# Attention, routed experts and a dense layer in one kernel: POOL's sums for the first dense block ahead of a scatter, and first loads and weight splits moved later

**Trace summary.** The page is one execution under the profiler, slowest core; times in us unless marked ns, Lnnn a source line. Parts: engine busy times, 40 slices in busy tenths (PEclk is TensorE's granted clock), DMA queues, the critical chain, the costliest instruction groups (busy, mean ns, idle before and its releaser), DMA issues.

```text
span 1958.1 us, 35480 instructions
## 1 busy us (share of the span) xinstructions
PE 1898.7 (97%) x13064; PEld 1725.6 (88%) x13065; DVE 996.8 (51%) x1920; ACT 818.8 (42%) x1719; POOL 518.0 (26%) x507
## 2 busy tenths in 40 slices
PE   7999889999999999999999989999999999999999
PEld 6888778898999999999989978999999999999998
DVE  4888733313213131321313157766666777777665
ACT  5888613323223231322323245444444444444444
POOL 2155442221222111222112142222223222222222
PEclk9999889999999999999999999999999999999999
DMA  9788524322213131221314121000011000000000
GB/s 235 180 180 175 133 59 140 123 72 88 91 46 139 43 129 43 94 88 48 134 43 138 58 72 55 32 32 32 32 49 48 32 32 32 32 32 32 32 32 22
DMA packets 94360, 152.22 MB, mean 78 GB/s; under 512 B 18912, under 2 KB 62048, under 8 KB 91488
## 3 DMA queue, kind: packets, MB, share of 16 engines
q1 hardware_dynamic: 70304, 100.24, 16.4%
q0 software_dynamic: 24000, 51.26, 9.6%
HBM read 110.54 MB, written 40.40 MB: 77 GB/s over the span
## 4 chain that ended last, share of the span: by engine, by line
PE 86%; DVE 4%; issue 4%; DMA 3%; POOL 2%; ACT 1%; ACTq 0%; DVEq 0%; SPq 0%; POOLq 0%; another core or an unknown queue 0%
PE banks L841 14%; PE banks L840 14%; PE banks L839 14%; PE banks L830 13%; PE banks L832 13%; PE banks L831 13%; PE banks L820 3%; DMA slot_row<-row_w,slot_w 2%; POOL slot_row L540 1%; PE banks L728 1%; PE banks L705 1%; DVE mx L1242 0%; DVE x_sb L1252 0%; POOL k_raw L501 0%; DVE w_lo L1398 0%
## 5 line engine op out<-in xcount | busy, mean ns | idle before, releaser
L830 PE MATMUL banks<-x_hi,w_hi 128*128 128x256 f32 x2304 | 639.0, 277 | 7.0 <-DVE x_lo L1417 4.0
L832 PE MATMUL banks<-x_hi,w_lo 128*128 128x256 f32 x2304 | 638.6, 277 | 4.1 <-issue 4.1
L831 PE MATMUL banks<-x_lo,w_hi 128*128 128x256 f32 x2304 | 638.7, 277 | 2.6 <-issue 2.6
L839 PE MATMUL banks<-w_hi,h_hi 128*128 128x512 f32 x1184 | 468.9, 396 | 5.5 <-DVE h_lo L1499 3.0
L841 PE MATMUL banks<-w_hi,h_lo 128*128 128x512 f32 x1184 | 467.2, 395 | 0.0
L840 PE MATMUL banks<-w_lo,h_hi 128*128 128x512 f32 x1184 | 464.4, 392 | 0.0
L830 PEld LDWEIGHTS banks<-x_hi,w_hi 128*128 128x128 f32 x2304 | 434.8, 189 | 10.3 <-DVE x_lo L1417 4.7
L831 PEld LDWEIGHTS banks<-x_lo,w_hi 128*128 128x128 f32 x2304 | 434.8, 189 | 5.7 <-issue 3.2
L832 PEld LDWEIGHTS banks<-x_hi,w_lo 128*128 128x128 f32 x2304 | 434.8, 189 | 4.7 <-issue 4.7
L668 POOL TENSOR_SCALAR large<-u_sq 128x512 uint8<-128x512 f32 x144 | 222.5, 1545 | 569.0 <-ACT u_sq L1150 302.4
L1424 DVE SCALAR_TENSOR_TENSOR h_lo<-banks,h_hi 128x512 fp32r<-128x512 f32 x144 | 99.6, 692 | 377.1 <-ACT h_hi L1079 196.0
(11 more groups left out here) (166 smaller groups left out, 2047.0 us busy)
## 6 DMA issues: line engine op xcount, KB each, us to landing
w_raw<-in_moe_w SPq DMA_DIRECT2D x32, 1024.0 KB
y<-y_rows SPq DMA_DIRECT2D x17, 1024.0 KB, 5.2
q_sb<-in_q SPq DMA_DIRECT2D x32, 288.0 KB
x_rows<-x_sb SPq DMA_DIRECT2D x32, 288.0 KB
out_x<-y_sb SPq DMA_DIRECT2D x36, 256.0 KB, 2.1
k_raw<-in_k SPq DMA_DIRECT2D x16, 288.0 KB
v_raw<-in_v SPq DMA_DIRECT2D x16, 288.0 KB
w_raw<-in_moe_w_in SPq DMA_DIRECT2D x4, 1024.0 KB
```

The source lines that it names most:

```text
L830: pe.matmul(part, hi, x_hi[:, c, :], start=(c == 0), stop=False)
L831: pe.matmul(part, hi, x_lo[:, c, :], start=False, stop=False)
L832: mm = pe.matmul(part, lo, x_hi[:, c, :], start=False, stop=(c == NC - 1))
L839: pe.matmul(p_y[m][:, :], hi, w_hi[par][:, o:o + DM], start=(j == 0), stop=False)
```

**Timings so far.**

| what | value |
| --- | --- |
| median of 3 runs | 1941.0 us (1938.81 to 1941.1) |
| the profiled execution | 1959.74 us, span 1958.1 us |
| TensorE matmul busy | 1898.7 us, 97% of the span |
| VectorE, ScalarE, POOL busy | 51%, 42%, 26% |
| DMA share, 0 to 50 us and 50 to 100 us | 0.97 and 0.77 |
| TensorE busy, 0 to 50 us and 50 to 100 us | 35.44 and 46.23 us |
| granted TensorE clock, 200 to 250 us and 250 to 300 us | 0.83 and 0.90 of full speed |
| read of the first dense block's rows (`y_first`) issued | at 1105.32 us |
| a read of 1 MB of expert outputs, issue to landing | 5.2 us median |

**Task.**

```python
# attention: q, k, v (8, 8, 576, 64); k and v averaged over 8 positions, 72 keys a head
scores = scale * q @ k_p.T;  attn = softmax(scores);  x = attn @ v_p     # -> x (4608, 512)
# routed experts: w1 (8, 512, 1024), w2 (8, 1024, 512)
noisy = x @ w_gate + log1p(exp(x @ w_noise)) * noise                     # (4608, 8)
# top two experts a token, weights from a softmax of the two
out[tokens of e] += weight * (relu(x @ w1[e]) @ w2[e])
# dense layer: w_in (512, 2048), w_out (2048, 512)
h = out @ w_in;  g = h - tanh(h);  result = g @ w_out
```

**Modification.**

- At the seam between experts and dense layer `combine_first` is cut in two. Its sums now stand right after POOL's block loop, before the last two scatters, and use `u_sq[1]` as scratch for `xg`; the part that waits for `xg` to be free and copies the result there (`place_first`) follows. The least number of blocks of the last expert goes from 4 to 5, and the read of `y_first` waits for the same number of blocks as before.
- Seven pieces of the dense layer's second weight, for five, are split before the first dense block, and so four, for six, after it.
- The noise is loaded after batch 0's loads, the first expert's two first weight chunks after those of batch 1 and batch 2, for all before batch 0. Their eight pieces are split two a batch in batches 2 to 5, for eight in batch 1.
- POOL's fill of the row table, its zero rows and its row numbers (write, wait, read) are issued at the end of its work for batch 0, not ahead of it.

```diff
-    MINB, MINB_LAST = 3, 4
+    MINB, MINB_LAST = 3, 5
-    MAXB = N * 2 // NB + MINB * E + 1 + AHEAD
+    MAXB = N * 2 // NB + MINB * E + 2 + AHEAD
-        SPLIT_FIRST, SPLIT_FROM = 5, 3
+        SPLIT_FIRST, SPLIT_FROM = 7, 3
@@ sync
-            sp.dma_start(noise_sb[:, :, :], noise.rearrange("(b p t) e -> p b (t e)", b=B, t=TT)).then_inc(loads0, 16)
             load_k(1, 0)
             load_v(1, 0)
-            for c in range(2):
-                load_w(c, w_src(0, c))
...
             body(0, ahead=True)
+            sp.dma_start(noise_sb[:, :, :], noise.rearrange("(b p t) e -> p b (t e)", b=B, t=TT)).then_inc(noise_in, 16)
             body(1, ahead=True)
+            load_w(0, w_src(0, 0))
             for b in range(2, B - 2):
                 body(b, ahead=True)
+                if b == 2:
+                    load_w(1, w_src(0, 1))
...
-            sp.wait_ge(y_out, (g0 + MINB_LAST - 1) * 32)
+            sp.wait_ge(y_out, (g0 + MINB_LAST - 2) * 32)
             settle(sp)
             sp.dma_start(y_first, yt_v[:, 0:1, :, :].rearrange("p b m n -> p (b m) n")).then_inc(y_first_in, 16)
@@ gpsimd
             pool.wait_ge(iotas, POOL_IOTAS)
-            (the four DMAs and the wait below stood here, before the loop over b)
             for b in range(B - 1):
...
                 add_keys(b + 1, 1)
                 add_values(b + 1, 1)
+                if b == 0:
+                    pool.dma_start(slot_row..., dump_i...).then_inc(zeroed, 16)
+                    pool.dma_start(x_rows[0:PAD, :], zero_x[:, :]).then_inc(zeroed, 16)
+                    pool.dma_start(row_flat..., row_all[:, :, :]).then_inc(row_flat_out, 16)
+                    pool.wait_ge(row_flat_out, 16)
+                    pool.dma_start(row_w[:, :, :], row_flat...).then_inc(row_w_in, 16)
...
-            def combine_first(g):
+            def combine_first():
 
                 pool.wait_ge(c_w_in, 32)
                 pool.wait_ge(y_first_in, 16)
+                for m in range(SUB):
+                    for i, to in enumerate((xg_b[:, m, :], u_sq[1][:, 0:DM])):
+                        pool.tensor_scalar(to, y_first[:, m, i * DM:(i + 1) * DM], c_w[i][:, m:m + 1], None, ALU.mult
+                                           ).then_inc(comb_first, 1)
+                    pool.wait_ge(comb_first, 3 * m + 2)
+                    pool.tensor_tensor(xg_b[:, m, :], xg_b[:, m, :], u_sq[1][:, 0:DM], ALU.add).then_inc(comb_first, 1)
+                    pool.wait_ge(comb_first, 3 * m + 3)
+
+            def place_first(g):
+
                 pool.wait_ge(t_done, g)
                 settle(pool)
                 for m in range(SUB):
-                    for i, to in enumerate((xg_b, xg)):
-                        pool.tensor_scalar(to[:, m, :], y_first[:, m, i * DM:(i + 1) * DM], c_w[i][:, m:m + 1], None, ALU.mult
-                                           ).then_inc(comb_first, 1)
-                for m in range(SUB):
-                    pool.wait_ge(comb_first, 2 * m + 2)
-                    pool.tensor_tensor(xg_b[:, m, :], xg_b[:, m, :], xg[:, m, :], ALU.add).then_inc(first_ready, 1)
-                for m in range(SUB):
-                    pool.wait_ge(first_ready, m + 1)
                     pool.dma_start(xg[:, m, :], xg_b[:, m, :]).then_inc(x_in, 16)
 
             most, g0, col = most_blocks(E - 1)
+            combine_first()
+            place_first(g0 + most + 2)
             last_rows(g0 + most, col + most * SUB, False)
-            combine_first(g0 + most + 2)
             last_rows(g0 + most + 1, col + most * SUB + SUB, True)
@@ tensor, vector
-                    pe.wait_ge(loads0, 5 * 16)
+                    pe.wait_ge(loads0, 4 * 16)
-                    dve.wait_ge(loads0, 5 * 16)
+                    dve.wait_ge(noise_in, 16)
@@ scalar and vector, in the loop over the heads s of a batch
-                    if isinstance(b, int) and b == 1:
-                        split(0, s, 0)
+                    if 2 <= b < 6 and s % 4 == 3:
+                        split(0, 2 * (b - 2) + s // 4, 0)
```

More of the change, by code:

```diff
@@ L198, in attention_moe_ffn @@
         p_y = [banks[:, 5 + i, :] for i in range(2)]
-        consts, dve_consts, loads0 = sem("consts"), sem("dve_consts"), sem("loads0")
+        consts, dve_consts, loads0, noise_in = sem("consts"), sem("dve_consts"), sem("loads0"), sem("noise_in")
         iotas, casts, late_added, table_read = sem("iotas"), sem("casts"), sem("late_added"), sem("table_read")
@@ L235, in attention_moe_ffn @@
         c_w_in, y_in, comb, comb1 = sem("c_w_in"), sem("y_in"), sem("comb"), sem("comb1")
-        y_first_in, comb_first, first_ready = sem("y_first_in"), sem("comb_first"), sem("first_ready")
+        y_first_in, comb_first = sem("y_first_in"), sem("comb_first")
         sq_ready, poly_ready, inner_ready = sem("sq_ready"), sem("poly_ready"), sem("inner_ready")
@@ L526, in _ @@
             pool.wait_ge(iotas, POOL_IOTAS)
-            pool.dma_start(slot_row.rearrange("(p n) o -> p (n o)", n=COLS), dump_i[:, :, :].rearrange("p b m -> p (b m)")).then_inc(zeroed, 16)
-            pool.dma_start(x_rows[0:PAD, :], zero_x[:, :]).then_inc(zeroed, 16)
             def scatter(b, begin, end):
@@ L541, in scatter @@
                                             row_w[:, b, n:n + 1], None).then_inc(scattered[k % 2], 16)
-            pool.dma_start(row_flat.rearrange("b (p k) -> p b k", k=2 * TT), row_all[:, :, :]).then_inc(row_flat_out, 16)
-            pool.wait_ge(row_flat_out, 16)
-            pool.dma_start(row_w[:, :, :], row_flat.rearrange("b (p n) -> p b n", n=WAY)).then_inc(row_w_in, 16)
             SOME = 5
@@ L555, in _ @@
                 add_values(b + 1, 1)
+                if b == 0:
+                    pool.dma_start(slot_row.rearrange("(p n) o -> p (n o)", n=COLS), dump_i[:, :, :].rearrange("p b m -> p (b m)")).then_inc(zeroed, 16)
+                    pool.dma_start(x_rows[0:PAD, :], zero_x[:, :]).then_inc(zeroed, 16)
+                    pool.dma_start(row_flat.rearrange("b (p k) -> p b k", k=2 * TT), row_all[:, :, :]).then_inc(row_flat_out, 16)
+                    pool.wait_ge(row_flat_out, 16)
+                    pool.dma_start(row_w[:, :, :], row_flat.rearrange("b (p n) -> p b n", n=WAY)).then_inc(row_w_in, 16)
                 if b >= 2:
```

**Predicted.** The prediction took TensorE to bound the kernel at the seam, waiting 6.8 us for POOL's copy. Gains of 6.8 + 0.5 + 1.5 = 8.8 us led to a forecast of 1932.5 us, range 1926.5 to 1937.5 us.

**Effect.** Faster: a run takes 0.60% less time than it did.

The changed kernel took 1930.14 us (median of 8 runs, 1928.41 to 1934.04) against 1940.5 us before (8 runs, 1938.81 to 1945.1): a ratio of 0.9940, with a 95% interval of 0.9928 to 0.9952. Run again on a second occasion, it took 1928.35 us beside 1941.83 us, a ratio of 0.9927 (0.9914 to 0.9940).

A forecast was written before the change was run, and what follows sets the result against it.

The forecast's parts named there:

- 6.8 us for TensorE's wait at the seam between experts and dense layer: Last expert's half block: TensorE's 6.8 us wait for POOL's copy of the first dense block's rows should go whole.
- 0.5 us for the splits around the first dense block: First dense block: later first VectorE work, but two fewer splits left at its end; between 0 and 1 us gained.
- 1.5 us for attention: Attention: 2.4 MB leave the first 50 us and eight splits spread over four batches; 1 to 2 us gained.
- the 1.4 us that was forecast: First dense block: seven splits ahead of it, for five, put its first VectorE work some 1.4 us later.
- no split disappears: Attention: VectorE waited 4.1 us for splits on ScalarE, but all splits remain; gain with the loads 1 to 2 us.
- VectorE waited only 1.2 us for the first loads: Attention's start: DMA engines 97% busy in the first 50 us, yet VectorE waited just 1.2 us for first loads.
- The way to the other side: Attention: first weight chunk lands after ScalarE reaches its split near 86 us, delaying several batches' softmax: 1945 us; slower given 0.05.

**Why the prediction was right, and where its terms were off.**

The forecast was 1932.5 us, with a range of 1926.5 to 1937.5 us. It was made from three gains, 8.8 us together: 6.8 us for TensorE's wait at the seam between experts and dense layer, 0.5 us for the splits around the first dense block, and 1.5 us for attention. Measured were 10.4 us on the first occasion (1930.14 against 1940.5 us) and 13.5 us on the second (1928.35 against 1941.83 us). Side and mechanism at the seam were right; two terms were too small, and one was empty. The parts timed alone come to some 12 us, so it is in part luck that the first total lies within 2 us of the sum.

- **The main cause: TensorE no longer waits for POOL's copy at the seam.** POOL did its sums between the last two scatters of expert output; now it does them in an idle stretch ahead of both. TensorE's wait of 6.8 us is gone, and the stretch between the two scatters went from 23.67 to 14.92 us. Moving the sums alone, with nothing else of the change, gave a ratio of 0.9964 (0.9950 to 0.9978), some 7 us, and that stretch was as short as in the changed kernel. By the traces this is the largest single part; by the times alone it and attention's part, below, lie too near to be ranked.
- **Its size was 8.75 us, not 6.8.** The forecast counted the wait and not what follows it. While TensorE stood idle the granted clock fell to its lower level, and the work behind the wait ran at 0.50 to 0.51 of full speed, its matmuls 0.43 us apart rather than 0.23. After the change the clock is 1.00 there. Making the wait shorter doesn't make this cheaper: with POOL's additions left out the wait was 5.0 us, and yet the stretch shrank by only 0.64 us, since TensorE then worked for 6 us at the lower level, for 3.4 us before. Of the three cases measured, the loss was gone only in the one without the wait.
- **Seven splits for five gained nothing, where 0.5 us was expected.** TensorE's wait of 2.5 us for a split did go, and a wait of 2.6 us for VectorE's `combine` of the next block took its place; the waits for the first results rose by 1.0 us, from 1.1 to 2.1 us, near the 1.4 us that was forecast. With the sums moved, seven pieces for five made TensorE's waits in that block 5.3 us in all, for 4.3 us. The number of pieces ahead of the block moves VectorE's work about but takes none of it away, and VectorE was busy for 3.9 of the last 4 us before that wait. What does help is to do the pieces where VectorE and ScalarE are idle: eight splits inside the last expert's half block brought the waits down to 2.6 us in all and the kernel to 1925.18 us against 1928.35 us for the change itself, ratios of 0.9914 (0.9901 to 0.9927) and 0.9927 (0.9914 to 0.9940).
- **Attention gave 5 to 7 us, not 1.5, and its source is the splits, not the loads.** With the attention part of the change alone the ratio was 0.9975 (0.9961 to 0.9988). The forecast held that no split disappears and so that moving them gains little; that step was wrong. Taken out of batch 1 and spread over batches 2 to 5, with every load where it was, they alone gave a ratio of 0.9966 (0.9950 to 0.9982). In batch 1 all eight stand, by the program, in the chain from one head to the next: ScalarE's copy is ahead of the exponentials, and VectorE's subtraction, which waits up to 2.3 us for that copy, is ahead of the maximum that the exponentials need. Three of them stand ahead of batch 0's last store, which came at 55.0 us without them, not at 58.3 to 61.1; the other five stand in the 26.8 us from there to batch 1's last store, which were 23.6 us without them. Letting VectorE run one piece behind ScalarE, with the splits left in batch 1, gave 0.9988 (0.9978 to 0.9997), so the order of the two engines is a part of it. Why the rest is dear in batch 1 and cheaper later isn't shown: by the mean of the traces the eight pieces cost some 8 us up to batch 1's last store (with the loads early), and spread over batches 2 to 5, or bunched in batch 3, some 4 us there.
- **The 2.4 MB of loads taken out of the first 50 us mattered little by themselves.** Noise and POOL's transfers moved alone: 1.0006 (0.9993 to 1.0019). Weight loads moved together with the splits: 0.9962 (0.9947 to 0.9976), against 0.9966 (0.9950 to 0.9982) for the splits without them. The forecast's reading that VectorE waited only 1.2 us for the first loads was right for this.
- **Part of the lead is given back.** At the end of batch 1 the changed kernel led by 8.6 us (76.48 against 85.09 us), at attention's last store by 5.2 us. The first lead is clear of the spread between executions (74.8 to 76.7 us in four traces with the new attention, 85.1 to 87.9 us in four with the old), the second barely (230.1 to 233.1 us, and 234.3 to 240.9 us). Batches 2 to 5 take 103 to 105 us in the seven traces with splits in them, and 99 to 102 us in the six with the splits in batch 1. The work of the splits is one reason. Late keys can be another. They were seen in one execution of a version with all eight splits in batch 6: batch 4, with no split in it, took 29.2 us for the 24 us of the two before it, with a wait of 2.8 us for keys and 1.5 us for values, and some 6.8 us at the lower clock; that version's time, 0.9993 (0.9981 to 1.0004), was that of before. How much each takes in the changed kernel itself wasn't separated.
- **The way to the other side didn't happen.** The first weight chunk was asked for at 66.35 us and ScalarE split it at 78.23 us, right behind its work before, with no wait for the chunk.

What stays open: whether spreading the splits is better than bunching them in a later batch. Bunched in batch 3, with the loads later, they gave 0.9983 (0.9969 to 0.9998), and spread with the same loads 0.9962 (0.9947 to 0.9976), which overlaps.

**What to carry to other kernels.**

- A wait of TensorE can cost more than it lasts when the clock falls with it (8.75 us for 6.8 us here), and shortening it may give next to nothing; look for an idle stretch of the helping engine in which the late work fits whole, as POOL's 18 us here.
- Work that must be done anyway still has a place where it is dear and one where it is cheap. Look at what stands behind it in the order of its engine, and put it where that engine waits for a long product rather than inside a chain of short steps that go from engine to engine.
- When one wait vanishes, read what the same engine waits for next, and which engine's total work sets it: here the 2.5 us for a split became 2.6 us for a sum by the same VectorE.

**What the runs showed of the hardware.**

- A wait of 6.8 us was followed by 3.4 us of work at the lower TensorE clock, a wait of 5.0 us by 6 us. Wait and loss together, each against the stretch with no wait, were nearly the same, 8.75 and 8.1 us. The clock was low for about 6.8 us both times; only how much of that fell on work differed. A wait of 3.5 us inside attention came with windows of 0.56 and 0.59 from 134 to 142 us, again about 6.8 us at the lower level. A wait of 2.6 us in the first dense block left the clock at 1.00 in one execution of the changed kernel and brought it to 0.68 over 4 us in another.
- The way from attention into the experts took 100.0 us in one execution of the kernel before and 84.3 to 91.0 us in the thirteen others profiled. In the long one the clock was 0.76 from 240 to 260 us, 0.92 from 260 to 280 us and 0.91 from 280 to 300 us. What started it wasn't looked for.
